# The second half's questions and answers on the other lanes, and eight sends a unit in place of four

### Which function is being tuned?

```python
# attention, for each token t
y[:, :, t] = np.einsum('bhd,bhde->bhe', q[:, :, t], state)
v_old = np.einsum('bhde,bhd->bhe', state, kt)
state = state + bt[:, :, :, None] * np.einsum('bhd,bhe->bhde', kt, vt - v_old)
...
# dense block; x is y with heads side by side, [3072, 384]
h = (x @ w1) * (x @ w2) @ w3
x = h @ w_out
...
# experts: e_idx = argmax(logits), for each expert e
h = np.maximum(x[mask] @ w1[e], 0.0)
out[mask] = gate_w[mask, None] * (h @ w2[e])
```

### What was edited?

For the second half (`x` = 1) the head `o` of a pair is written to the lanes of the other head, `lanes_of(o ^ x)`, by questions and answers. In `yT` the two heads of a pair are therefore exchanged for the second 64 tokens, and a unit goes to `xT` in eight DMAs, four for each half, of half the columns each. The three waits for `sent` count to twice the number. The changes of the state (L1475) stay as they are.

```diff
-                for o, first, last, k in ((0, 0, 32, 0), (0, 32, D, 1), (1, 0, 16, 1), (1, 16, D, 2)):
-                    row = (o * D + first) * HH % P
-                    sp.dma_start(xT[row:row + (last - first) * HH, k, b * P:b * P + P],
-                                 yT[PAD * o + first:PAD * o + last, b]).then_inc(sent[b], 16)
+                for x in range(2):
+                    for o, first, last, k in ((0, 0, 32, 0), (0, 32, D, 1), (1, 0, 16, 1), (1, 16, D, 2)):
+                        row, lane0 = (o * D + first) * HH % P, PAD * (o ^ x)
+                        sp.dma_start(xT[row:row + (last - first) * HH, k, b * P + R * x:b * P + R * x + R],
+                                     yT[lane0 + first:lane0 + last, b, :, rows_of(x)]).then_inc(sent[b], 16)
...
-                        act.wait_ge(sent[u % B], 64 * (u // B))
+                        act.wait_ge(sent[u % B], 128 * (u // B))
...
-                    act.wait_ge(sent[b], 64 * (c + 1))
+                    act.wait_ge(sent[b], 128 * (c + 1))
...
-                            last = mm(y_of(slot_of(d, x))[lanes_of(o), j, :], state[lanes_of(o), u % B, j, :],
+                            last = mm(y_of(slot_of(d, x))[lanes_of(o ^ x), j, :], state[lanes_of(o), u % B, j, :],
                                       kq[lanes_of(o), question_slot(u), x, j, :], start=(j == 0), stop=True,
                                       skip_group_check=True)
...
-                            mm(y_of(slot_of(d, x))[lanes_of(o), j, :], told[rows_of(x), o * HH + j, :],
+                            mm(y_of(slot_of(d, x))[lanes_of(o ^ x), j, :], told[rows_of(x), o * HH + j, :],
                                am[rows_of(x), 1 + u % RING, o, j, :], start=False, stop=True,
                                skip_group_check=True)
```

More of the change, by code:

```diff
@@ L498, in _ @@
             for b in range(B):
-                sp.wait_ge(sent[b], 64 * C)
+                sp.wait_ge(sent[b], 128 * C)
             sp.wait_ge(q["y_taken"], UNITS + 1)
@@ L622, in _ @@
             for b in range(B):
-                pool.wait_ge(sent[b], 64 * C)
+                pool.wait_ge(sent[b], 128 * C)
             nc.gpsimd.memset(index[:, NO_SLOT, 0:1], 0)
```

### What did one profiled run look like?

One profiled execution on the slowest core, in us unless ns is written; L12 is line 12 of the kernel. 1 busy time (PEld: TensorE's weight loads), 2 busy tenths in 40 slices (PEclk: granted clock), 3 DMA queues, 4 the chain that ended last, 5 costly groups with the idle time before them and its releaser, 6 DMA issues.

```text
span 914.3 us, 29619 instructions
## 1 busy us (share of the span) xinstructions
PE 841.5 (92%) x12005; PEld 693.1 (76%) x12006; DVE 489.4 (54%) x882; ACT 341.0 (37%) x628; POOL 327.1 (36%) x373
## 2 busy tenths in 40 slices
PE   4999889999999999999999999982699999999995
PEld 3665557788778877877788788881588999989985
DVE  2577657766676677667767732425473333333331
ACT  1444444444644454445535522311442222122220
POOL 6344445454434443444344203902032222222211
PEclk9999988999999999999999999995799999999998
DMA  7434211111121112111211110006501111111111
GB/s 257 131 106 137 84 53 45 41 41 40 40 75 41 40 40 74 41 41 40 75 32 31 26 56 17 35 16 254 215 29 45 44 34 43 41 43 40 37 44 30
DMA packets 44634, 58.35 MB, mean 64 GB/s; under 512 B 8424, under 2 KB 36856, under 8 KB 43616
## 3 DMA queue, kind: packets, MB, share of 16 engines
q1 hardware_dynamic: 40992, 46.15, 16.8%
q0 software_dynamic: 3520, 10.44, 3.7%
HBM read 42.41 MB, written 9.84 MB: 57 GB/s over the span
## 4 chain that ended last, share of the span: by engine, by line
PE 43%; DVE 3%; DMA 2%; issue 2%; POOL 1%; ACT 1%; DVEq 0%; POOLq 0%; ACTq 0%
PE banks L1662 12%; PE banks L1676 11%; PE banks L1515 8%; PE banks L1533 5%; PE banks L1693 2%; DMA xs<-kept_rows,index_now 1%; PE banks L1642 1%; ACT experts L854 1%; PE banks L1453 1%; DVE xr L1005 0%; PE banks L1465 0%; PE banks L1443 0%; DMA out<-ys,index_now 0%; PE banks L1371 0%; PE banks L1325 0%
## 5 line engine op out<-in xcount | busy, mean ns | idle before, releaser
L1515 PE MATMUL banks<-xr,w12r 128*128 128x512 f32 x864 | 222.6, 404 | 0.6 <-DVE xr L1005 0.5
L1515 PEld LDWEIGHTS banks<-xr,w12r 128*128 128x128 f32 x864 | 156.2, 189 | 37.2 <-DVE xr L1005 2.5
L1662 PE MATMUL banks<-experts,kept 128*128 x486 | 123.7, 409 | 8.9 <-DVE experts L1256 8.1
L1676 PE MATMUL banks<-experts,kept 128*128 x624 | 115.1, 340 | 0.0
L1662 PEld LDWEIGHTS banks<-experts,kept 128*128 128x128 f32 x486 | 92.2, 194 | 30.0 <-issue 9.6
L1533 PE MATMUL banks<-kept,hr 128*128 128x392 f32 x576 | 112.1, 346 | 0.0
L1676 PEld LDWEIGHTS banks<-experts,kept 128*128 128x128 f32 x624 | 107.3, 188 | 0.0
L566 POOL TENSOR_TENSOR kb<-keys,beta_sb 128x384 f32<-128x384 f32 x24 | 29.1, 1214 | 210.5 <-PE banks L1475 210.5
L1533 PEld LDWEIGHTS banks<-kept,hr 128*128 128x128 f32 x576 | 100.7, 188 | 2.0
L697 ACT ACTIVATE inv<-banks 128x512 f16<-128x512 f32 x96 | 57.1, 595 | 62.8 <-PE banks L1371 62.3
L931 DVE TENSOR_TENSOR picked<-inv,masks_sb 128x512 f16<-128x512 f16 x96 | 48.5, 505 | 50.4 <-ACT inv L697 49.9
(11 more groups left out here) (160 smaller groups left out, 1296.8 us busy)
## 6 DMA issues: line engine op xcount, KB each, us to landing
raw<-in_moe_w SPq DMA_DIRECT2D x6, 1536.0 KB, 7.6
kq<-in_qT SPq DMA_DIRECT2D x24, 256.0 KB, 2.7
vals<-in_v SPq DMA_DIRECT2D x25, 192.0 KB, 3.3
kept_rows<-rows SPq DMA_DIRECT2D x6, 770.0 KB, 4.8
kraw<-in_k SPq DMA_DIRECT2D x24, 192.0 KB, 2.5
w3T<-in_w3T SPq DMA_DIRECT2D x8, 512.0 KB, 4.7
w<-in_w SPq DMA_DIRECT2D x8, 384.0 KB, 3.9
xT<-yT SPq DMA_DIRECT2D x48, 64.0 KB, 2.3
```

Source lines behind the costliest of these rows:

```text
L1515: last = mm(psum[:, UP + w, :], w12r[:, p, w, k, j * P:(j + 1) * P], xr[:, r, k, :], start=(k == 0 and p == r), stop=(k == KT - 1 and p == 1))
L1662: last = mm(psum[:, f, :], xsr[:, w, p, k, :], experts[:, bass.ds(slot * (2 * WE) + at, FF // 2)], start=(k == 0 and p == r), stop=(k == K ...
L1676: last = mm(psum[:, 4 + w, 0:DM], hTr[:, p, k, :], experts[:, bass.ds(slot * (2 * WE) + at, DM)], start=(k == 0 and p == r), stop=(k == FT ...
```

### How long did it take before?

| | before |
|---|---|
| time, median of 3 runs | 916.18 us (914.41 to 917.54) |
| the profiled execution's own time | 916.15 us |
| its span | 914.3 us |
| TensorE (PE) busy | 841.5 us, 92% |
| VectorE (DVE) busy | 489.4 us, 54% |
| ScalarE (ACT) busy | 341.0 us, 37% |
| GpSimd (POOL) busy | 327.1 us, 36% |
| share of the chain that ended last: PE | 43% |
| questions, L1453, 768 matmuls | 25.9 us busy |
| answers, L1465, 768 matmuls | 17.0 us busy |

### What did the forecast say?

TensorE was taken to limit the recurrence from 46.7 to 554.5 us. 916.2 - 8.5 (questions) + 1 (waits) + 10.5 (stalls behind late sends) = 919, less some 1.5 of hidden waits: 917.7 us, between 910 and 923.

### Did it help?

The edit cost 0.94% of the run time.

The changed kernel takes 925.24 us, median of 6 executions (921.74 to 927.37), against 916.08 us for the kernel before: ratio 1.0094, 95% interval 1.0078 to 1.0111. It is 9.2 us slower. The profiled execution took 925.45 us, its span is 923.6 us.

What follows compares the result with a forecast made beforehand.

Steps and rivals of the forecast that it cites:

- the questions would save about 0.4 us in a full step: Recurrence, 32 questions on four tiles: 0.7 to 0.75 us instead of 1.13, 0.37 us saved in each of 23 full steps.
- 8.5 us less 1 us that waits keep back: Recurrence: saving of the questions over 23 full steps, 8.5 us, of which waits for VectorE may keep back 1 us.
- the sends would end 2.5 us later: SyncE's DMA queue: eight issues take 5.0 us where four take 2.49, so a unit is complete 2.5 us later.
- The rival that half-sized sends issue or land in half the time: DMA sends: one strongest way to the other side; the 8.5 us stay, time 908 us; chance of faster 0.23.
- there was nearly no slack ahead of the split: Group ends: ScalarE already waits 0.20 us for the DMA, and its take of the inverse holds TensorE up by 0.26 us.
- the first group had slack: First of six groups of units: it starts later in its turn, so only the other five should stall TensorE.
- the price of a boundary: Group ends: five of six groups stall TensorE by 1.6 to 2.4 us each, about 10.5 us.
- 1.5 us that would hide other waits: Group ends: some 1.5 us of the stall hides waits that are there anyway, and is taken off the sum.
- The sum: Whole kernel: 916.2 - 8.5 + 1 + 10.5 = 919, less some 1.5 us, gives 917.7 us; chance of slower 0.37.
- The other side that I named: Sends issue or land in half the time, or other engines' slack absorbs the late split: 908 us; chance of faster 0.23.

### Why was the prediction wrong?

The main cause of the measured 9.2 us: a unit's eight issues take SyncE's queue 5.8 us in place of 2.5, ScalarE must wait for the last of them before it splits the chunk, and TensorE stands still behind ScalarE or behind the split data, 12.7 us more in the whole kernel, and then runs part of its products at half clock. With the same eight sends, but the first half of a chunk's last unit sent one turn early, the kernel took 911.2 us in place of 925.2. The forecast was 917.7 us, in a range from 910 to 923.

- **That the questions would save about 0.4 us in a full step was right.** From questions to answers the time fell from 1.13 to 0.72 us. 32 questions on four tiles of the array are issued as fast as other products of nearly that form. With the matmuls changed and the old sends kept the kernel took 0.9928 of the time before.
- **That this sums to 8.5 us less 1 us that waits keep back was a little high.** It measured 6.6 us by that ratio. Seven of the steps won 0.15 us or less, and in three of them the wait for VectorE's masked scores grew from 0.22 us to between 0.46 and 0.51.
- **That the sends would end 2.5 us later was right in kind and short in size.** I took twice the four issues, 5.0 us. Eight in a row took 5.3 to 6.3 us, since now and then one of them takes 1.3 to 1.9 us in place of 0.6. The rival that half-sized sends issue or land in half the time was wrong: the median issue took 0.60 us with either size, and landing 1.9 us in place of 2.3.
- **That there was nearly no slack ahead of the split was right.** ScalarE's wait for the sends rose from 0.2 to 15.9 us over six chunks.
- **That the first group had slack was wrong.** TensorE waited 1.71 us for `xr` there after the change, and 0.48 us before it and with the first half sent early. Half clock behind that wait is not new: its nine products took 3.83 us before the change and 4.24 after.
- **The step that failed most is the price of a boundary: "1.6 to 2.4 us each, about 10.5 us", less 1.5 us that would hide other waits.** The waits alone were near that size, 2.4 us at each of chunks 1 to 4 on average (10.4 - 0.7 us in four) and 3.0 us at chunks 0 and 5 together. The 1.5 us of hidden waits were about right too: at chunks 1 to 4 waits for VectorE of 1.8 us are gone. Left out was what a wait does to TensorE afterwards: the granted clock fell to half, and behind the wait of chunk 2 nine dense products took 4.21 us in place of 2.34. With twelve spare products in each of four waits the clock stayed at full speed, and these four boundaries took 5.7 us less in the profiled execution. The sum had nothing for this. The whole price, the change against the change with its half sent early, is 14.1 us, where I had 9 net.
- **The sum.** I had -7.5 + 10.5 - 1.5 = +1.5 us. Measured are -6.6 for the matmuls, +12.7 of waits, -1.8 hidden and +5.7 for the clock, +10.0 us in all, against 9.2 us in the medians; the last three are from single profiled executions. So the range was missed mainly by the clock, then by the longer waits and the smaller gain. The other side that I named, sends absorbed by slack at 908 us, is near what the early send gives, 911 us, but the kernel as changed has no such slack.

The two parts do not add up by themselves. The eight sends cost 11.7 us with the old matmuls and 14 to 15 us with the new ones. In the profiled executions half clock came behind all four waits of chunks 1 to 4 in the changed kernel and behind two of four with the old matmuls. The mean granted clocks of the executions agree: four of the six with the old matmuls had a mean granted clock of 0.968 to 0.970, and those of the changed kernel 0.961 to 0.967. Why the one kernel met half clock more often is left open.

Also open is why two of the three faster kernels lose some 2.5 us in the expert stage, which the change does not touch. From the first transpose of that stage to the end of the span it takes 280.2 us before, 280.6 us after the change, 282.6 us with the matmuls alone and 282.8 us with the half sent early, but 280.1 us with the half sent early and ScalarE's split moved. The kernel with the half sent early has a wait for gathered rows of 1.92 us there, in its timeline of TensorE:

```profile
673.33 0.55 PE L1650 MATMUL banks<-planes_sb,xs 128*128 128x128 f32 x3 [1.92 <-DMA xs<-kept_rows,index_now]
673.69 6.00 PE L1684 MATMUL banks<-experts,kept 128*128 x24
```

In the kernel before that wait is 0.98 us, and the 24 products behind it take 4.45 us, not 6.00. The kernel with the matmuls alone waits 1.93 us at the same place. No run shows what makes the gather land later, or whether it does so in every execution of these kernels.

### What carries over to other kernels?

Cutting a transfer into more DMAs lengthens the issue of all of them with the number of issues; pieces of 64 KB and of 16 KB cost about the same here. Look up which consumer waits for the last one, how much it waits already, and what stands behind that wait in the consumer's program. When a part of the data is ready a step earlier, send that part then; here this turned a loss of 9 us into a gain of 5.5. Price a new wait on TensorE of some 2 us at more than its length, since the clock of the products behind it may fall to half, and read slack from the row with a wait of 0.2 us, not from where the work stands in the program.

### What did the hardware show beyond what was expected?

- **The issue of a DMA has a price of its own.** The median issue took 0.60 us before, with sends of 64 and 32 KB, and 0.60 us after, with 32 and 16 KB. With the old matmuls, eight issues by halves of tokens (256-byte rows) or by halves of lanes (512-byte rows) gave 927 and 930 us. The Trainium skill, "DMA: Bandwidth & Descriptors", Specifications, names 512 bytes as the least for line rate. The same page, "Why small descriptors are slow (HBM only)", excepts transfers from SBUF to SBUF, as these are, and the runs agree: they show no cost of the 256-byte rows.
- **TensorE's clock follows a wait, but not each time.** The wait of 2.66 us was followed by half clock for 6 us; one of 2.12 us in the kernel with the sends alone was followed by none. The Trainium skill, "TensorE: Matmul & The Clock Gate", Part 1, says that the clock is set by how busy the array has lately been and is either 1.2 or 2.4 GHz; the trace agrees, with 0.50 behind the bare wait and 1.00 behind the filled one.
- **Four tiles may write two banks crosswise.** In the questions both 64-row halves of the array write to the same bank, to different lanes of it, before the change with two tiles and after it with four. After it the next group starts 0.72 us behind them, of which about 0.22 us, the mean duration of one, is an estimate of the wait for their end; the past values, where each half has a bank of its own, take 0.50 us. The Trainium skill, "TensorEngine Tiling (Array Packing)", Restrictions and Gotchas, says that different row tiles cannot access the same PSUM bank simultaneously. No cost of that shows here: by this estimate the pace is the same.
